# Order of work within an attention step, and narrower turns, in a fused attention and feed-forward kernel

### Which function is being tuned?

```python
scores = scale * np.matmul(q, k.transpose(0, 1, 3, 2))
cum = np.cumsum(np.log(np.clip(f, 0.0001, 1.0)), axis=-1)
decay = cum[:, :, :, None] - cum[:, :, None, :]
scores = np.where(causal, -1000000000.0, scores + decay)
attn = np.exp(scores - np.max(scores, axis=-1, keepdims=True))
attn = attn / (np.sum(attn, axis=-1, keepdims=True) + 1e-09)
attn_out = np.matmul(attn, v)
x = attn_out.transpose(0, 2, 1, 3).reshape(B * S, H * D)
x = (1.0 / (1.0 + np.exp(-(x @ w_gate))) * (x @ w_val)) @ w_out
h = x @ w_in
out = np.where(h > 0.0, h, np.exp(np.minimum(h, 0.0)) - 1.0) @ w2_out
```

### What was edited?

GpSimd: `hide` of tiles 4 and 3 come first, then the doubled keys, then low parts, weights and four scalings, then the masks of tiles 2 and 1, the fifth scaling, the mask of tile 0 and the value cut, all within the step of their own head. VectorE: the reciprocals (`total`) of head s move from step s+1, behind its first maximum, to the end of step s; the low part of q moves ahead of the last two maxima. ScalarE and PE get a new order of the same calls; on PE three value groups stand in a row between the turns of tiles 3 and 4. The turns of 64 rows (tile 0 of the probabilities, the last chunk of q and k) use 64 columns of the identity and 64 rows, which makes one zero fill of `raw` unnecessary.

```diff
--- before.py
+++ after.py
@@ -748,7 +748,7 @@
                 if h not in HEADS:
                     return
                 pool.wait_ge(s_khi, h + 1)
-                need(pool, s_mask, QT * h + 1 if h > 0 else 0)
+                need(pool, s_mask, QT * h + 2 if h > 0 else 0)
                 nc.gpsimd.tensor_scalar(k2[0:D, h % 2, 0, :], k2[D:2 * D, h % 2, 0, :].bitcast(F32), 1.0, 1.0,
                                         ALU.mult, ALU.mult).then_inc(s_kdup, 1)
                 pool.wait_ge(s_kdup, h + 1)
@@ -822,29 +822,28 @@
                 nc.gpsimd.tensor_scalar(part_slot(c)[:, 0], stage[:, c % 4], 1.0, 1.0, ALU.mult, ALU.mult
                                         ).then_inc(s_ohi, 1)
 
-            pool.wait_ge(s_zero, 5)
+            pool.wait_ge(s_zero, 4)
             for s in STEPS:
-                hide(s - 1, 1)
-                hide(s - 1, 0)
-                cut_v(s - 1)
-                cut_v_lo(s - 2)
+                if s in X_STEP:
+                    add_x(*X_STEP[s])
+                if s == 0:
+                    double_k(0)
+                hide(s, 4)
+                hide(s, 3)
+                if s > 0:
+                    double_k(s)
+                cut_v_lo(s - 1)
                 for c in CUT_STEP.get(s, []):
                     part_hi(c)
-                if s == 0:
-                    double_k(s)
-                    hide(s, 4)
-                else:
-                    hide(s, 4)
-                    double_k(s)
-                if s in X_STEP:
-                    add_x(*X_STEP[s])
-                hide(s, 3)
-                hide(s, 2)
                 scale(s - 1, 0)
                 scale(s - 1, 1)
                 scale(s - 1, 2)
                 scale(s - 1, 3)
+                hide(s, 2)
+                hide(s, 1)
                 scale(s - 1, 4)
+                hide(s, 0)
+                cut_v(s)
 
 
             pool.wait_ge(s_pv, NH)
@@ -1045,27 +1044,27 @@
                 if s == 0:
                     first_decay()
                 exps(s, 4)
-                early(s - 1, 1)
-                early(s - 1, 2)
                 output(s - 2)
                 pt_hi(s - 1, 1)
-                pt_hi(s - 1, 2)
-                k_hi(s + 1)
                 early(s - 1, 3)
                 early(s - 1, 4)
                 early(s - 1, 5)
+                k_hi(s + 1)
+                pt_hi(s - 1, 2)
                 pt_hi(s - 1, 3)
+                early(s, 0)
+                q_hi(s + 1)
                 exps(s, 3)
-                q_hi(s + 1)
+                exps(s, 2)
                 pt_hi(s - 1, 4)
-                exps(s, 2)
                 exps(s, 1)
                 exps(s, 0)
                 if s == NH - 1:
                     nc.scalar.activation(spare[:, 0:1], ident[:, 0:1], ACT.Sigmoid)
                 if s + 1 in X_STEP:
                     cut_x(*X_STEP[s + 1])
-                early(s, 0)
+                early(s, 1)
+                early(s, 2)
 
             for ti in range(len(ORDER1)):
                 w = TILES[ORDER1[ti]][1]
@@ -1138,7 +1137,6 @@
                 return nc.vector.tensor_tensor(dst, src, hi_part.bitcast(F32), ALU.subtract)
 
             nc.vector.memset(ones, 1.0).then_inc(s_ones, 1)
-            nc.vector.memset(raw[REST:P, :, 4, :, :], 0.0).then_inc(s_zero, 1)
             nc.vector.memset(rawv[REST:P, :, 0, :], 0.0).then_inc(s_zero, 1)
             nc.vector.memset(k2[D:2 * D, :, 1, :].bitcast(F32), 0.0).then_inc(s_zero, 1)
             nc.vector.memset(probs[:, :, 0:P], 0.0).then_inc(s_zero, 1)
@@ -1260,21 +1258,21 @@
 
             for s in STEPS:
                 maxima(s, 4)
-                total(s - 1)
                 for c in CUT_STEP.get(s - 1, []):
                     part_lo(c)
                 if s in X_STEP:
                     cut_x(*X_STEP[s])
                 maxima(s, 3)
+                pt_lo(s - 1, 1)
                 maxima(s, 2)
-                pt_lo(s - 1, 1)
+                k_lo(s + 1)
                 pt_lo(s - 1, 2)
-                k_lo(s + 1)
                 pt_lo(s - 1, 3)
+                q_lo(s + 1)
                 maxima(s, 1)
                 maxima(s, 0)
-                q_lo(s + 1)
                 pt_lo(s - 1, 4)
+                total(s)
 
             for ti in range(len(ORDER1)):
                 w = TILES[ORDER1[ti]][1]
@@ -1366,7 +1364,7 @@
         @block.tensor
         def _(pe):
             pe.wait_ge(s_const, 5)
-            pe.wait_ge(s_zero, 5)
+            pe.wait_ge(s_zero, 4)
 
             def qk_turn(h):
 
@@ -1375,8 +1373,9 @@
                 pe.wait_ge(s_raw[h % 3], 64 * (h // 3) + 64)
                 need(pe, s_o, h - 2)
                 for c in range(QT):
-                    both = raw[:, h % 3, c, :, :].rearrange("p a d -> p (a d)")
-                    last = nc.tensor.transpose(flat[:, Q_AT + c * P:Q_AT + (c + 1) * P], both, ident[:, :])
+                    n = P if c < QT - 1 else REST
+                    both = raw[0:n, h % 3, c, :, :].rearrange("p a d -> p (a d)")
+                    last = nc.tensor.transpose(flat[:, Q_AT + c * P:Q_AT + c * P + n], both, ident[0:n, 0:n])
                 last.then_inc(s_qt, 1)
 
             def scores(h, t):
@@ -1409,7 +1408,8 @@
                 need(pe, s_ptlo, {1: TURNS * h, 2: 0, 3: TURNS * h + 1, 4: TURNS * h + 3}[t])
                 if t == 1:
                     pe.wait_ge(s_prob, QT * h + 1)
-                    nc.tensor.transpose(flat[:, t_at(1):t_at(1) + P], probs[:, h % 2, 0:P], ident[:, :])
+                    nc.tensor.transpose(flat[:, t_at(1):t_at(1) + REST], probs[0:REST, h % 2, 0:P],
+                                        ident[0:REST, 0:REST])
                 pe.wait_ge(s_prob, QT * h + t + 1)
                 for kt in range(t + 1):
                     c0 = PCOL[t] + (0 if kt == 0 else START[kt])
@@ -1484,22 +1484,22 @@
                 if s == 0:
                     spread_row()
                 scores(s, 4)
-                early(s - 1, 5)
                 products(s - 2)
                 scores(s, 3)
+                turn(s - 1, 1)
+                early(s, 0)
+                qk_turn(s + 1)
+                turn(s - 1, 2)
                 scores(s, 2)
-                turn(s - 1, 1)
-                turn(s - 1, 2)
-                qk_turn(s + 1)
-                early(s, 0)
                 turn(s - 1, 3)
                 early(s, 1)
+                early(s, 2)
+                early(s, 3)
+                turn(s - 1, 4)
                 scores(s, 1)
-                early(s, 2)
                 scores(s, 0)
-                turn(s - 1, 4)
-                early(s, 3)
                 early(s, 4)
+                early(s, 5)
 
             def gate(ti, j):
                 n = U1 * ti + j
```

### What does the profiler show before the change?

One profiled execution on the slowest core, in us unless ns is written; L12 is line 12 of the kernel. 1 busy time (PEld: TensorE's weight loads), 2 busy tenths in 40 slices (PEclk: granted clock), 3 DMA queues, 4 the chain that ended last, 5 costly groups with the idle time before them and its releaser, 6 DMA issues.

```text
span 1080.8 us, 16584 instructions
## 1 busy us (share of the span) xinstructions
PE 1055.4 (98%) x5718; PEld 928.9 (86%) x5718; DVE 579.5 (54%) x1192; ACT 530.1 (49%) x1174; POOL 399.2 (37%) x615
## 2 busy tenths in 40 slices
PE   7999999999999999999999999998998999999998
PEld 6988888888887878888899888998998988888887
DVE  6788777777653643323232244777778764332323
ACT  5777787787772222222222133667666662222222
POOL 4789888777751511000010134544354331000000
PEclk9999999999999999999999999999999999999999
DMA  5777789778743634223130301342333464434423
GB/s 124 180 211 214 159 227 225 198 213 210 201 124 123 211 88 146 69 79 96 49 98 2 117 20 40 98 170 94 132 132 108 148 222 147 137 105 128 136 79 117
DMA packets 148195, 145.36 MB, mean 134 GB/s; under 512 B 66640, under 2 KB 102992, under 8 KB 148112
## 3 DMA queue, kind: packets, MB, share of 16 engines
q1 hardware_dynamic: 147056, 144.04, 46.3%
q10 hardware_dynamic: 1056, 0.26, 0.1%
HBM read 97.00 MB, written 47.26 MB: 133 GB/s over the span
## 4 chain that ended last, share of the span: by engine, by line
PE 82%; DVE 6%; POOL 4%; ACT 3%; issue 2%; DMA 2%; SPq 1%; ACTq 0%; DVEq 0%; POOLq 0%
PE ps L1581 18%; PE ps L1441 16%; PE ps L1443 16%; PE ps L1442 16%; PE ps L1436 4%; PE ps L1417 4%; PE ps L1401 2%; PE ps L1402 2%; DVE wgo L1138 2%; PE ps L1379 2%; PE ps L1454 1%; POOL probs L734 1%; DMA stage<-in_moe_w_out_dram 1%; DVE late_acts L1243 1%; DVE wv L1138 1%
## 5 line engine op out<-in xcount | busy, mean ns | idle before, releaser
L1581 PE MATMUL ps<-wgo,hid 128*128 128x512 f32 x594 | 140.8, 393 | 1.9 <-DVE hid L1138 1.9
L1581 PEld LDWEIGHTS ps<-wgo,hid 128*128 128x128 f32 x594 | 112.5, 190 | 26.0 <-issue 2.2
L1138 DVE TENSOR_TENSOR hid<-xp,hid 128x512 fp32r<-128x512 f32 (+2 forms) x81 | 51.7, 638 | 126.1 <-ACT hid L1036 126.0
L1441 PE MATMUL ps<-acts,wgo 128*128 128x512 f32 (+2 forms) x306 | 110.6, 361 | 4.2 <-DVE late_vbuf L1138 4.2
L1036 ACT CAST hid<-xp 128x512 fp32r<-128x512 f32 (+1 forms) x80 | 46.1, 578 | 137.2 <-PE ps L1581 136.6
L1442 PE MATMUL ps<-acts,wgo 128*128 128x512 f32 (+2 forms) x306 | 110.4, 361 | 0.0
L1443 PE MATMUL ps<-acts,wgo 128*128 128x512 f32 (+2 forms) x306 | 110.3, 361 | 0.0
L1178 DVE CUSTOM_DVE_ANT_0 probs<-ps,decay 128x576 f32<-128x576 f32 (+4 forms) x160 | 74.7, 486 | 59.2 <-PE ps L1402 57.0
L1076 ACT ACTIVATE sig<-ps 128x512 f32<-128x512 f32 (+1 forms) x60 | 33.3, 555 | 142.5 <-PE ps L1443 142.5
L1441 PE MATMUL ps<-acts,wv 128*128 128x512 f32 (+2 forms) x262 | 102.3, 391 | 0.0
L773 POOL TENSOR_TENSOR xp<-xp 128x512 f32<-128x512 f32 (+1 forms) x28 | 35.7, 1276 | 167.2 <-DMA xp<-x_scratch 166.3
(11 more groups left out here) (199 smaller groups left out, 2440.1 us busy)
## 6 DMA issues: line engine op xcount, KB each, us to landing
hidden_scratch<-late_acts SPq DMA_DIRECT2D x96, 192.0 KB, 1.9
decay<-cum_scratch SPq DMA_DIRECT2D x62, 288.0 KB, 4.7
xp<-hidden_scratch SPq DMA_DIRECT2D x64, 256.0 KB, 2.7
xp<-x_scratch SPq DMA_DIRECT2D x48, 256.0 KB, 4.2
x_scratch<-xo SPq DMA_DIRECT2D x64, 144.0 KB, 3.0
val_scratch<-gval SPq DMA_DIRECT2D x36, 256.0 KB, 2.8
vbuf<-val_scratch SPq DMA_DIRECT2D x36, 256.0 KB, 2.7
stage<-in_moe_w_out_dram SPq DMA_DIRECT2D x28, 256.0 KB, 3.8
```

What stands on the lines that cost most here:

```text
L1138: return nc.vector.tensor_tensor(dst, src, hi_part.bitcast(F32), ALU.subtract)
L1441: nc.tensor.matmul(o, w(0), x(0), start=start, stop=False)
L1581: last = nc.tensor.matmul(o, hid[:, n % 2, a, m * P:(m + 1) * P], out2_w(u)[:, lo, :], start=u == 0 and a + lo == 0, stop=u == U2 - 1 and ...
```

### How long did it take before?

| | |
|---|---|
| median of 3 runs | 1079.73 us (1078.8 to 1080.1) |
| the profiled execution's own time | 1082.57 us |
| its span in the profile | 1080.8 us |
| PE busy | 1055.4 us (98%) |
| PE weight loads busy | 928.9 us (86%) |
| VectorE (DVE) busy | 579.5 us (54%) |
| ScalarE (ACT) busy | 530.1 us (49%) |
| GpSimd (POOL) busy | 399.2 us (37%) |
| share of PE in the chain that ended last | 82% |
| first and last turn of tile 0 (one per head) | 20.7 and 323.0 us |

### What did the forecast say?

PE was taken to bound attention from the twelfth head on, and a chain of waits the first eleven steps. 1079.7 - 5.5 (early steps) - 1.5 (narrower turns) = 1072.7 us; predicted 1073 us, range 1067 to 1080 us.

### What happened to the run time?

Change in run time: +4.7%.

| | before | after |
|---|---|---|
| median | 1079.51 us (1078.8 to 1080.1, 4 runs) | 1131.29 us (1125.65 to 1133.35, 4 runs) |
| span of the profiled execution | 1080.8 us | 1128.0 us |
| mean granted clock | 0.995 | 0.986 |
| starts of the first and last product with the values (one per head) | 27.48 and 329.63 us | 29.09 and 378.75 us |

The ratio is 1.0472, 95% interval 1.0431 to 1.0512: slower by 51.8 us, where 1073 us was forecast. The span grew by 47.2 us. The 31 intervals between the first and the last value product grew from 302.15 to 349.66 us, which is 47.5 us. So the whole loss lies inside the attention steps.

What follows compares the result with a forecast made beforehand.

Steps and rivals of the forecast that it cites:

- This takes that chain off PE's path: First eleven steps: doubled keys ahead of scalings and value cuts, about 9.25 to 8.7 us a step, 5.5 us gained.
- The chain itself: First steps: after the maximum, POOL's mask, four scalings (2.63 us), masks, value cuts, doubled keys (0.68 us), then scores.
- The forecast's bad case: Every step: reciprocals delay the next maximum, 0.2 us late at PE in 32 steps, no early gain: 1086 us.
- Nothing in a new order shortens a stretch in which PE does not wait.: From the twelfth head on, PE-bound at 9.94 us a step: only the narrower turns can help there.
- If the stream sets their pace, 0.11 us a step; if the weight load does, nothing: Two 64-column turns a step: 3.5 us gained over 32 heads if streaming sets the pace, otherwise nothing; 1.5 us taken.
- The reading of the bound: PE bounds attention from the twelfth head on, 9.94 us a step; first steps average about 9.25 us, PE needing 8.44.

### Why was the prediction wrong?

The kernel took 1131.29 us where 1073 us was forecast from 1079.5. The main cause is the place of one call, GpSimd's sum of two activation loads. The change put it at the head of 12 of the steps, ahead of the doubled keys (GpSimd's copy of the keys, without which PE can't begin the next head's scores). There it waits for its transfer (16.8 us in 9 waits) and PE then waits for the keys (13.1 us in 7 waits, up to 2.5 us). Moving that one call behind the doubled keys brought the kernel from 1131.29 to 1108.97 us, 22.3 of the 51.8 us lost. The second cause is also one of order: VectorE's low part of k, which nothing needs soon, went ahead of the low parts of the turned tiles, which PE waits for (12.2 us back when it alone was moved). The third is the narrower turns (transpositions on PE) of 64 rows, 11.6 us when they alone were added to the kernel before. With all three taken back the kernel took 1089.85 us.

- **"This takes that chain off PE's path", 5.5 us gained in the first eleven steps.** This is the step that failed most. The forecast was that GpSimd's chain of scalings, value cuts and doubled keys would no longer hold PE, because the keys now go first. It judged the order by the sum of GpSimd's work (7.8 us a step, 9.1 us with an activation sum), and by that sum all fits. It left out that the diff also moves the activation sum, from behind the doubled keys to the head of the step. What stands first in an in-order list must have its operand ready. The transfer took the same time, 4.4 us to landing before and 4.5 us after, but GpSimd asked for it earlier: its waits for it rose from 2.4 to 16.8 us, and in the first sum step it stood 2.63 us. The transfer also started later in the step. SyncE issues it behind the next decay load, which waits for the step's last maximum, and the change moved that maximum towards the end of the step:

```profile
56.07 0.99 SPq L516 DMA_DIRECT2D xp<-x_scratch  x2
```

```profile
63.12 1.04 SPq L516 DMA_DIRECT2D xp<-x_scratch  x2
```

  In the kernel before (the first line) that is 2.77 us after the scores that began at 53.30 us, in the changed one (the second) 3.60 us after those that began at 59.52 us. The keys behind the sum came at 71.55 us and PE, ready at about 70.0 us, waited 2.50 us. The first ten steps took 10.22 to 13.34 us, where 8.7 us on average was forecast; in the kernel before they took 8.93 to 10.49 us.

- **The chain itself was read from a long step.** The chain through GpSimd was taken from 80 to 98 us, the stretch of a 9.77 us step with an activation sum. In the shorter steps, between 35 and 59 us, the chain of the kernel before never touches GpSimd: it leaves PE only for one high part on ScalarE and one low part on VectorE, which the turn of tile 4 needs, and the doubled keys were ready at 44.01 us for scores that began at 44.37. PE's counted waits for the doubled keys were 0.9 us in three waits in all of attention. One part of the forecast held: with the reciprocals at the step's end the scalings began 1.07 us behind the scores instead of 2.20. It did not help, since they were not what PE waited for in those steps.

- **A stop of PE was priced at its own length.** The forecast's bad case took 0.2 us a step, 32 times, and no more. After some of the stops that came the granted clock fell. The windows of the changed kernel (us, busy time and count of PE, its loads, VectorE, ScalarE, GpSimd; granted clock; DMA share; GB/s):

```profile
90.00:95.00 5.00, 3.71 (x32) 3.32 (x30) 4.33 (x11) 4.11 (x12) 1.99 (x4) 1.00 0.66 217
95.00:100.00 5.00, 2.98 (x10) 2.72 (x11) 2.20 (x6) 1.36 (x3) 4.75 (x11) 0.65 0.83 196
100.00:105.00 5.00, 5.00 (x26) 4.00 (x25) 2.78 (x5) 1.59 (x5) 1.62 (x4) 0.67 0.38 92
105.00:110.00 5.00, 4.10 (x37) 3.90 (x36) 3.98 (x11) 4.19 (x11) 3.64 (x7) 1.00 0.15 35
```

  The 2.42 us stop ended at 97.02 us. The mean clocks of 0.65 and 0.67 are stretches at 1.2 GHz mixed with stretches at 2.4 GHz. The stretch from the scores of tile 4 to the turn of tile 0 took 5.61 us there (97.02 to 102.63) and 3.17 us one step later (109.93 to 113.10): 2.44 us more, as much again as the stop. Over all of attention the windows below full clock fall short by 8.5 us (an estimate from the windows of 5 us), and with the sum behind the doubled keys there were none.

- **"Nothing in a new order shortens a stretch in which PE does not wait."** True, but only half of it was drawn: an order can lengthen such a stretch. From the twelfth head on the forecast took no loss, and the steps that PE fills went from 9.94 to 10.85 us. The turn of tile 4 reuses PSUM columns that VectorE frees with the low part of tile 3. The change put the low part of k (0.76 us), which only the next step's scores need, ahead of that, and moved the scores of tile 2 later. VectorE's timeline in the changed kernel:

```profile
55.13 0.49 DVE L1176 CUSTOM_DVE_ANT_0 probs<-ps,decay 128x320 f32<-128x320 f32 x1 [0.90 <-PE ps L1401]
55.54 0.08 DVE L1176 DVE_READ_ACCUMULATOR2_ANT negmax<- 128x1 f32 x1
55.66 0.76 DVE L1137 TENSOR_TENSOR k<-ps,k 64x576 fp32r<-64x576 f32 x1
56.45 1.16 DVE L1137 TENSOR_TENSOR pt<-ps,pt 128x384 fp32r<-128x384 f32 x2
```

  and PE's:

```profile
55.25 1.50 PE L1454 MATMUL ps<-ident 128*128 128x128 f32 x12
57.66 0.55 PE L1417 MATMUL ps<-ident,probs 128*128 128x128 f32 x3 [0.90 <-DVE pt L1137]
```

  VectorE's two low parts end at 57.61 us and PE's turn starts at 57.66 us. PE's waits of this kind rose from 0.3 to 12.3 us. With the low part of k behind them, steps became 0.39 us shorter (10.85 to 10.46 us).

- **"If the stream sets their pace, 0.11 us a step; if the weight load does, nothing", 1.5 us gained by the narrower turns.** The fork left out the branch that held: between turns of 128 rows the weights of a 64-row turn no longer load ahead of its product, and PE-bound steps grew from 9.94 to 10.45 us. With 96 rows and columns the time was that of before (ratio 0.9991, 0.9976 to 1.0007), so the cost comes with the 64-row shape and not with a narrow turn. The 32 fewer columns in two turns gave no gain that the times can tell; in the trace the steps that PE fills took 9.91 instead of 9.93 us.

- **The way to the other side that the prediction named, late reciprocals for 1086 us.** They were not what cost. With the reciprocals left at the step's end and the three causes taken back, the later steps took 9.95 to 9.98 us against 9.93 to 9.94, so late reciprocals can cost no more than 0.05 us there. In the first steps, 9.33 us against 8.94 with the three taken back, the reciprocals are not on the chain of waits. They did hold GpSimd (20 waits, 20.7 us, in the changed kernel), which had time to spare.

- **The reading of the bound.** That PE fills the steps from the twelfth head on (9.94 us a step) was right. For the first ones the forecast took 9.25 us as the average and did not list the steps one by one: the first three took 8.93 to 9.04 us, those between two sum steps 9.27 and those with a sum 9.77. So most of what could be gained lay in the steps with a sum, where the change put the new wait. Two terms of the working are also off, without effect on the result: a step has 20 turns and not 15 (five are those of q and k), and the six groups of three value products took 0.68 to 0.78 us each in the step from 205.08 us, 4.44 us together instead of 4.14, which puts PE's own work in a first step under the 8.44 us that the forecast used.

The first steps show the causes side by side: 8.94 us before, 0.46 us more with the narrow turns alone, 0.40 us less when the low part of k was moved back, 0.39 us left with all three taken back, against 1.28 us more (10.22) in the changed kernel. Over the whole kernel the costs do not simply add: 22.3 and 12.2 us come back one at a time and 11.6 us appear alone, 46.1 us together, while all three at once bring 41.4 us. What one stop hides another shows: with the low part of k alone moved back, PE's waits for the keys rose from 13.1 to 17.4 us.

### What carries over to other kernels?

When the lists of in-order engines are rearranged, go through every call that moves, ask of each what it waits for at its new place and who stands behind it, and put a call that waits for a transfer behind those that another engine needs; a comparison of busy sums says nothing on this. Look also at what the new order does to the issue of the transfer itself: here it left 0.83 us later in the step. A transfer's consumer can be held from both sides: the same sum cost 22.3 us when it stood too early, and 17.3 us when it stood so late that the engine that copies its result stopped. Read the chain of waits from a short step as well as from a long one before you price what a new order takes off it. Check the row counts of neighbouring weight tiles (96 among 128 was free, 64 among 128 cost 0.18 us a tile on average), and do not cut rows or columns of a turn unless a trace shows that they set its pace.

### What did the runs show of the hardware?

- A transpose whose stationary tile has 64 rows, between tiles of 128 rows, starts at the same time as its weight load instead of 0.14 us behind it. Two in a step made a PE-bound step 0.51 us longer (10.45 against 9.94 us). With 96 rows the load ran ahead again and the time did not change.
- The granted clock fell after stops of PE of 2.11 to 2.50 us among loosely filled steps (5 us windows down to 0.76, 0.65 and 0.78 of full speed) and also after one of 1.89 us in a late, full step (0.66 from 225 to 230 us). It stayed at 1.00 in the windows around the stop of 1.56 us at 168.57 us and around the stops of 0.90 us. With the activation sum behind the scalings it stayed at 1.00 after stops of about 2.2 us (ending at 71.01 and 113.98 us), and fell after one of 2.20 and one of 1.97 us (0.80 and 0.71 in the windows from 90 and 125 us). So the length of the stop alone does not decide; what does, the runs do not show.
- A transfer that SyncE issues in order behind another that waits starts later when that one does: the activation load left 3.60 instead of 2.77 us behind the scores, with the landing time unchanged (4.5 and 4.4 us).
